# Attention on one core: turning the next pair's queries and keys in steps 1 and 2, in one head's banks

## The chip, the cores and the metric

One core of a Trainium2 chip runs the whole kernel. The metric is the time of the kernel on the device in microseconds. Each engine (TensorE for products and transposes, VectorE, ScalarE, GpSimd, and SyncE, which issues the DMAs here) runs its own list of instructions in order; semaphores tie them together.

## The reference

Three parts follow each other: attention with a bias from relative positions, a bilinear layer, and a mixture of eight experts with one expert per token. The change touches the attention part only (batch 4, 8 heads, 576 positions, head dimension 64):

```python
scores = (1/8) * q @ k.T                       # 576 x 576 for each of 4 x 8 heads
bias = relu(x * w1 + b1) @ w2                  # x from |i - j| and i; one 576 x 576 table per head
attn = exp(scores + bias - max) ; attn /= attn.sum(-1) + 1e-9
out = attn @ v
x = moe(out)   # (x @ a) * (x @ b) @ w3 @ w_out, then the eight experts
```

## The kernel before

The kernel has four stages, one after another: the bias table, attention (about 120 to 412 us of the span), the bilinear layer, and the experts. In attention a pair is two heads of one batch entry; there are 16 pairs (`PAIRS`), numbered `n`, with `e` = 0 or 1 for the head. Pair 0 is written out by itself, then a hardware loop runs seven times over two pairs (odd and even ones), and pair 15 is written out again. The 576 queries of a pair are five tiles (`QT`), of 128 rows for tiles 0 to 3 and 64 for tile 4; in tile 4 both heads share the 128 partitions, so it is one unit instead of two. A pair is worked in five steps, `qt` = 0 to 4, and each engine has its own list for a step, written out by hand in a function `pair`.

The work is spread over steps as a pipeline. In step `qt` of a pair:

- TensorE turns (transposes) the normalised probabilities of tile `qt` (`turn`, lines 646, 649, 655), multiplies some key tiles of a finished group of queries with the values (`mix`, lines 692, 696, 700; the table `MIX` says which), and makes the scores three tiles ahead (`scores`, line 630, and line 636 for tile 4). "Later" tiles run on into the next pair: in step 2 the scores are those of tile 0 of the next pair.
- VectorE forms the reciprocals of the row sums one tile ahead (`sums`, lines 582 and 584), adds the bias to the scores two tiles ahead and takes the row minimum (`add_bias`, line 561), first for head 0, then for head 1, and copies its half of the turned probabilities out of PSUM (`keep`, line 571, and 574 to 576 for tile 4).
- ScalarE copies the other half (`keep`, lines 510, 512) and takes the exponentials two tiles ahead with their sums (`exp`, line 503), and moves finished outputs (`out`, line 519).
- GpSimd normalises the probabilities one tile ahead (`norm`, lines 474 to 480).

The scores live in `psS`, four PSUM banks: `psS[:, 0]` is two banks for head 0 and `psS[:, 1]` two for head 1. Scores of tile `qt + 3` may be written once the bias addition of tile `qt + 2` has read the same banks (the semaphore `biased`). Tile 4's scores of both heads lie in `psS[:, 0]`.

Queries and keys come from memory untransposed. `prep` (TensorE, line 615) turns one head of the next pair: 14 transposes of half tiles into the banks of that head in `psS`; then ScalarE copies the upper halves out (`prep_up`, lines 495 and 496) and VectorE the lower ones (`prep_low`, lines 547 and 548). Before the change all of this happens in step 0 of a pair for both heads: `prep` of head 0 into head 0's banks, of head 1 into head 1's, between the turn and the mixing, and the scores of step 0 wait for both copies.

SyncE issues loads in a hand-written order, one loop turn per pair of heads `c` over the four batch entries `b`: `load` (queries and keys, twelve DMAs, waits until the turning two pairs before is done), `load_values` (waits for a `mix`), and `next_bias` (the bias of one query tile for the next two heads, waits for the last use of the old one).

Of the kernel before, what the change touches and what calls it, by code (L numbers as in the profile page):

```python
# [362 lines left out]
def attention_stage(nc, a, sem, sb):  # L363
# [28 lines left out]
    upper_x, mixed, o_ev = sem("upper_x"), sem("mixed"), sem("o_ev")  # L392


    MIX = {0: (1, 1, (0, 1)), 1: (1, 1, (2, 3)), 2: (1, 1, (4,)), 3: (0, 0, (0, 1, 2)), 4: (0, 0, (3, 4))}
    DONE = {2: (1, 1), 4: (0, 0)}

    NORMS = 2 * (QT - 1) + 3
# [22 lines left out]
    with nc.Block() as block:  # L421
        @block.sync
        def _(sp):
            def load(b, c):
                n = c * B + b
                if not (isinstance(n, int) and n < 2):
                    sp.wait_ge(prep_tr, n * 2 - 2)
                load_qk(sp, a, b, c, b % 2)

            def load_values(b, c):  # L430
                n = c * B + b
                if not (isinstance(n, int) and n < 2):
                    sp.wait_ge(mixed, n * 2 - 2)
                load_v(sp, a, b, c, b % 2)

            def next_bias(c, qt):
                sp.wait_ge(biased, (c * (B * QT) - QT + qt + 1) * 2)
                load_bias(sp, a, c, qt)


            load(1, 0)
            load_values(1, 0)
            load(2, 0)
            load(3, 0)
            with sp.Fori(1, H // 2) as c:
                for b in range(3):
                    load(b, c)
                    if b < 2:
                        load_values(b + 2, c - 1)
                    for qt in ((), (0, 1), (2, 3, 4))[b]:  # L450
                        next_bias(c, qt)
                load_values(0, c)
                load(3, c)
                load_values(1, c)
            load_values(2, H // 2 - 1)
            load_values(3, H // 2 - 1)
            sp.wait_ge(prep_tr, PAIRS * 2)
            for f in range(EARLY):
                load_w_tile(sp, a, f)
# [28 lines left out]

        @block.scalar
        def _(act):  # L490
            def prep_up(n, par, e):

                act.wait_ge(prep_tr, n * 2 + e + 1)
                up = psS[:, e, 0:512].rearrange("p (t i) -> p t i", i=HQ)
                act.activation(q4[:, par, e, 0:5 - e, 0, :], up[:, 0:5 - e, :], ACT.Copy, scale=-SCALE)
                act.activation(k4[:, par, e, e:3, 0, :], up[:, 5:8 - e, :], ACT.Copy).then_inc(qk_up, 1)

            def exp(n, par, qt, e):
                if e == units(qt):
                    return  # L500
                w = (par + qt) % 2
                act.wait_ge(biased, n * 2 * QT + 2 * qt + e + 1)
                act.activation(t[:, w, e, :], t[:, w, e, :], ACT.Exp, bias=tmin[:, w, e:e + 1], scale=-1.0,  # L503
                               accum_out=rsum[:, w, e:e + 1]).then_inc(exped, 2 // units(qt))

            def keep(n, par, qt):

                act.wait_ge(turned, n * 2 * QT + 2 * qt + 2)
                if qt < QT - 1:
                    act.activation(pt[:, par, :, qt * P:qt * P + HQ], psAX.rearrange("p (k q) -> p k q", q=HQ), ACT.Copy).then_inc(ptA_ok, 1)  # L510
                else:
                    act.activation(pt[:, par, 0:QT - 1, qt * P:S], psA[:, 0:(QT - 1) * HQ].rearrange("p (k q) -> p k q", q=HQ), ACT.Copy).then_inc(ptA_ok, 1)

            def out(n, grp):

                c0, c1 = GROUPS[grp]
                act.wait_ge(mixed, n * 2 + grp + 1)
                hold(act, a.passed)
                act.activation(xT[:, ds(n * S + c0, c1 - c0)], psO[:, 0:c1 - c0], ACT.Copy).then_inc(o_ev, 1)  # L519

            def pair(n, par, first=False, last=False):
                for qt in range(QT):
                    keep(n, par, qt)
                    if qt < QT - 2 or not last:
                        exp(*later(n, par, qt, 2), 0)
                    if qt == 0 and not last:
                        prep_up(n + 1, 1 - par, 0)
                        prep_up(n + 1, 1 - par, 1)
                    if qt < QT - 2 or not last:
                        exp(*later(n, par, qt, 2), 1)  # L530
                    if qt in DONE and not (first and qt == 2):
                        out(n - DONE[qt][0], DONE[qt][1])
            for e in range(2):
                prep_up(0, 0, e)
            for qt in range(2):
                for e in range(2):
                    exp(0, 0, qt, e)
            run_pairs(act, pair)
            out(PAIRS - 1, 1)

        @block.vector
        def _(dve):
            def prep_low(n, par, e):

                dve.wait_ge(prep_tr, n * 2 + e + 1)
                low = psS[:, e, 512:1024].rearrange("p (t i) -> p t i", i=HQ)
                dve.tensor_scalar(q4[:, par, e, 0:4 + e, 1, :], low[:, 0:4 + e, :], -SCALE, None, ALU.mult)
                dve.tensor_copy(k4[:, par, e, 0:2 + e, 1, :], low[:, 5:7 + e, :]).then_inc(qk_low, 1)

# [36 lines left out]
            def pair(n, par, first=False, last=False):  # L586
                for qt in range(QT):
                    more, most = qt < QT - 1 or not last, qt < QT - 2 or not last
                    if more:
                        sums(*later(n, par, qt, 1))  # L590
                    if most:
                        add_bias(*later(n, par, qt, 2), 0)
                        add_bias(*later(n, par, qt, 2), 1)
                    keep(n, par, qt)
                    if qt == 0 and not last:
                        for e in range(2):
                            prep_low(n + 1, 1 - par, e)
            for e in range(2):
                prep_low(0, 0, e)
            for qt in range(2):  # L600
                for e in range(2):
                    add_bias(0, 0, qt, e, first=True)
# [2 lines left out]

        @block.tensor
        def _(pe):
            def prep(n, par, e):

                up, low = slice(0, HQ), slice(HQ, P)  # L610
                half = (up, low)[e]

                def turned_half(rows, z, raw):
                    at = rows.start // HQ * 512 + z * HQ
                    return pe.transpose(psS[:, e, at:at + HQ], raw, a.ident[rows, rows])

                for t in range(4):
                    for rows in (up, low):
                        turned_half(rows, t, qraw[rows, par, e * 4 + t, :, :].rearrange("p w d -> p (w d)"))
                turned_half(half, 4, qraw[half, par, 8, :, :].rearrange("p w d -> p (w d)"))  # L620
                for t in range(2):
                    for rows in (up, low):
                        turned_half(rows, 5 + t + (e if rows is low else 0), kraw[rows, par, e * 2 + t, :])
                turned_half(half, 5 if e else 7, kraw[half, par, 4, :]).then_inc(prep_tr, 1)
# [79 lines left out]
            def pair(n, par, first=False, last=False):  # L704
                for qt in range(QT):
                    turn(n, par, qt, first and qt == 0)
                    back, grp, tiles = MIX[qt]
                    if qt == 0 and not last:
                        pe.wait_ge(qk_in[1 - par], ((n + 1) // 2 + 1) * 16 * QK_LOADS)
                        for e in range(2):  # L710
                            pe.wait_ge(biased, (n * QT + qt + 2) * 2 + e + 1)
                            hold(pe, a.passed)
                            prep(n + 1, 1 - par, e)
                    if not (first and back):
                        mix(n - back, 1 - par if back else par, grp, tiles)
                    if qt < QT - 3 or not last:
                        for e in range(2):
                            if qt == 0 and not last:
                                pe.wait_ge(qk_up, (n + 1) * 2 + e + 1)
                                pe.wait_ge(qk_low, (n + 1) * 2 + e + 1)  # L720
                            else:

                                pe.wait_ge(biased, (n * QT + qt + 2) * 2 + e + 1)
                            scores(*later(n, par, qt, 3), e)
            pe.wait_ge(qk_in[0], 16 * QK_LOADS)
            for e in range(2):
                prep(0, 0, e)
            for qt in range(3):
                for e in range(2):
                    if qt == 0:  # L730
# [732 lines left out]
```

## Time and profile before

| | us |
|---|---|
| time, median of 3 runs (1049.33 to 1049.62) | 1049.57 |
| the profiled execution | 1047.77 |
| its span, first to last instruction | 1045.9 |
| TensorE busy | 954.3 (91%) |
| VectorE busy | 482.9 (46%) |
| ScalarE busy | 445.2 (43%) |
| GpSimd busy | 318.8 (30%) |
| granted clock of TensorE, mean | 0.970 |

In the rows below PE is TensorE, PEld its weight loads, DVE VectorE, ACT ScalarE, POOL GpSimd and SPq the queue of SyncE; L615 is line 615 of the kernel. All times count from the start of the span. Pair 9 (289.74 to 307.07 us) is used for most rows; the pairs between 152 and 393 us repeat each other, odd ones like pair 9 and even ones like the pair after it.

### The profile page before, as it was taken

To read this page: it belongs to the slowest core of one execution; us is meant where nothing else is said; L and a number is where in the kernel's file an instruction comes from. 1 tells how busy PE (TensorE), PEld (TensorE's weight loads), DVE (VectorE), ACT (ScalarE), POOL (GpSimd) and SP (SyncE) were. 2 spreads that over 40 slices of the span, in tenths; PEclk is the share of its full clock that TensorE was granted. 3 is DMA by queue.
4 is the path that set the end of the run, shared out by engine and by line. 5 is a ranking of instruction groups with operands and counts; after the bars stand their busy time and mean duration, and the time that the engine had idled before them with its cause. 6 is when DMAs were issued, how large, how long until landed. Compare 5 with 4: busy or idle time off the path is not lost. (4 is left out here: it accounts for less than half of the span.)

```text
span 1045.9 us, 20652 instructions
## 1 busy us (share of the span) xinstructions
PE 954.3 (91%) x6821; PEld 756.3 (72%) x6822; DVE 482.9 (46%) x1085; ACT 445.2 (43%) x869; POOL 318.8 (30%) x361
## 2 busy tenths in 40 slices
PE   2899779999999998999999999999369999999996
PEld 0355556666666666989898989898358787888874
DVE  7878467777776775521212121211771515511123
ACT  3667266676676764412121212121342525522233
POOL 5000066666666663202020202011412212221221
PEclk8999889999999999999999999999689999999999
DMA  7442633534525222200000000040073514521111
GB/s 220 159 167 105 200 87 87 160 83 101 136 57 155 71 58 58 71 31 1 31 0 30 0 27 3 20 171 20 11 263 129 199 50 133 202 93 40 40 37 30
DMA packets 109796, 92.42 MB, mean 88 GB/s; under 512 B 66685, under 2 KB 84221, under 8 KB 109759
## 3 DMA queue, kind: packets, MB, share of 16 engines
q1 hardware_dynamic: 106238, 81.19, 25.3%
q0 software_dynamic: 3520, 10.75, 3.1%
q8 instruction: 21, 0.34, 0.1%
q14 instruction: 17, 0.13, 0.0%
HBM read 71.58 MB, written 21.12 MB: 89 GB/s over the span
## 5 line engine op out<-in xcount | busy, mean ns | idle before, releaser
L474 POOL TENSOR_TENSOR prob<-t,rinv 128x576 f32<-128x576 f32 x128 | 144.1, 1147 | 194.2 <-DVE rinv L584 165.5
L808 POOL TENSOR_TENSOR hlo<-prod,hhi 128x384 fp32r<-128x384 f32 x48 | 49.0, 1022 | 255.6 <-ACT hhi L827 255.6
L561 DVE CUSTOM_DVE_ANT_1 t<-psS,bias_t 128x576 f32<-128x576 f32 x144 | 104.8, 761 | 22.0 <-issue 8.5
L503 ACT ACTIVATE t<-t,tmin 128x576 f32<-128x576 f32 x144 | 110.4, 769 | 7.6 <-DVE tmin L561 6.3
L866 DVE TENSOR_TENSOR prod<-left,psS 128x384 f32<-128x384 f32 x48 | 26.6, 554 | 157.2 <-PE psS L919 157.2
L1279 DVE TENSOR_TENSOR htl<-psTO,hth 128x512 fp32r<-128x512 f32 x42 | 28.9, 691 | 145.8 <-ACT hth L1157 145.8
L630 PE MATMUL psS<-k,q 64*128 64x288 f32 x512 | 83.5, 446 | 6.6 <-DVE tmin L561 5.3
L919 PE MATMUL psS<-xhi,whi 128*128 128x384 f32 x384 | 83.2, 337 | 2.2 <-DVE xhi L853 2.2
L919 PE MATMUL psS<-xhi,wlo 128*128 128x384 f32 x384 | 82.9, 337 | 0.0
L919 PE MATMUL psS<-xlo,whi 128*128 128x384 f32 x384 | 82.0, 335 | 0.0
L692 PE MATMUL psTO<-pt,vraw 128*64 128x320 f32 (+1 forms) x512 | 76.0, 418 | 1.4 <-ACT xT L519 0.7
L510 ACT ACTIVATE pt<-psTO 128x640 f32<-128x640 f32 x64 | 45.1, 705 | 64.6 <-PE psTO L655 64.6
L630 PEld LDWEIGHTS psS<-k,q 64*128 64x128 f32 x512 | 45.8, 194 | 36.7 <-issue 18.0
L827 ACT ACTIVATE hhi<-prod 128x384 fp32r<-128x384 f32 x48 | 25.2, 526 | 108.3 <-DVE prod L866 108.3
L646 PEld LDWEIGHTS psTO<-ident,prob 64*128 64x128 f32 x656 | 53.3, 141 | 23.6 <-issue 15.6
L919 PEld LDWEIGHTS psS<-xhi,whi 128*128 128x128 f32 x384 | 68.2, 189 | 2.3 <-DVE xhi L853 2.3
L919 PEld LDWEIGHTS psS<-xhi,wlo 128*128 128x128 f32 x384 | 68.6, 189 | 0.0
L919 PEld LDWEIGHTS psS<-xlo,whi 128*128 128x128 f32 x384 | 68.3, 189 | 0.0
L186 ACT ACTIVATE hid<-bias_t,b1c 128x576 f32<-128x576 f32 (+17 forms) x72 | 50.2, 747 | 33.9 <-PE psS L279 33.2
L1267 DVE TENSOR_TENSOR ewl<-xT,ewh 128x1024 fp32r<-128x1024 f32 x44 | 51.3, 1221 | 28.8 <-ACT ewh L1142 28.1
L646 PE MATMUL psTO<-ident,prob 64*128 64x64 f32 x656 | 57.9, 226 | 4.2 <-POOL prob L474 1.8
L931 PE MATMUL psTO<-w3o_hi,hhi 128*128 128x512 f32 x144 | 57.1, 397 | 0.0
(187 smaller groups left out, 1915.2 us busy)
## 6 DMA issues: line engine op xcount, KB each, us to landing
xT<-in_moe_w SPq DMA_DIRECT2D x56, 512.0 KB, 5.7
bias_scratch<-bias_t SPq DMA_DIRECT2D x12, 886.5 KB, 3.8
qraw<-in_q SPq DMA_DIRECT2D x64, 128.0 KB, 2.3
bias_t<-bias_scratch SPq DMA_DIRECT2D x16, 288.0 KB, 2.7
x_scratch<-x SPq DMA_DIRECT2D x18, 256.0 KB, 2.0
kraw<-in_k SPq DMA_DIRECT2D x32, 128.0 KB, 2.2
vraw<-in_v SPq DMA_DIRECT2D x32, 128.0 KB, 2.3
bias_t<-bias_scratch SPq DMA_DIRECT2D x16, 256.0 KB, 3.7
```

Source lines behind the costliest of these rows:

```text
L186: act.activation(hid[:, m % 2, k, 0:n], dist[:, 0:n], ACT.Relu, bias=b1c[:, 0:1], scale=slope[:, r:r + 1]).then_inc(hid_act, 1)
L474: pool.tensor_tensor(prob[:, w, e * S:(e + 1) * S], t[:, w, e, :], rinv[:, w, e:e + 1].broadcast_to([P, S]), ALU.mult).then_inc(normed, 1)
L503: act.activation(t[:, w, e, :], t[:, w, e, :], ACT.Exp, bias=tmin[:, w, e:e + 1], scale=-1.0, accum_out=rsum[:, w, e:e + 1]).then_inc(expe ...
L510: act.activation(pt[:, par, :, qt * P:qt * P + HQ], psAX.rearrange("p (k q) -> p k q", q=HQ), ACT.Copy).then_inc(ptA_ok, 1)
L561: dve.tensor_tensor_reduce(out=t[:, w, e, :].rearrange("p (j a) -> p a j", a=2), in0=psS[:, e, :].rearrange("p (a j) -> p a j", a=2)[:, :, ...
L630: last = pe.matmul(psS[:, e, w * 512:w * 512 + HS], q2[rows, par, e, qt * P:(qt + 1) * P], k2[rows, par, e, at:at + HS], start=True, stop= ...
L646: return pe.transpose(psAX[:, z * HQ:(z + 1) * HQ], p[upper, at:at + P], a.ident[upper, upper])
L692: pe.matmul(psO[e * D:(e + 1) * D, 0:c1 - c0], vraw[:, par, kt, e, :], pt[:, par, e * (QT - 1) + kt, c0:c1], start=(kt == 0), stop=False)
L808: pool.tensor_tensor(hlo[:, f, :], prod[:, f % 2, :], hhi[:, f, :].bitcast(F32), ALU.subtract).then_inc(h_lo, 1)
L919: last = pe.matmul(o, w[:, i, k, f * P:(f + 1) * P], x[:, k, :], start=(z == 0), stop=(z == len(ops) - 1))
L931: last = pe.matmul(psX[:, s % 2, :], h[:, f, c], w[:, f, :], start=(z == 0), stop=(z == len(ops) - 1))
L1267: dve.tensor_tensor(wl[:, k, i, :], wraw[:, i, :], wh[:, k, i, :].bitcast(F32), ALU.subtract).then_inc(w_lo, 1)
```

## The change

The next pair's two heads are turned one after the other in different steps, both in the banks of head 1. Head 0 is turned in step 1, after the mixing, once both bias additions of that step's tile are through; the scores that follow in step 1 are those of tile 4 and lie in head 0's banks. Head 1 is turned in step 2, between the turn and the mixing, once head 0's copies are out. ScalarE copies head 0 after both exponentials of step 1 and head 1 after the one of step 2; VectorE copies after its `keep` of the same steps. Step 0 then has none of it, and its scores wait for `biased` as elsewhere. One tile of mixing moves from step 1 to step 2. SyncE issues the five bias tiles of the next heads before, not around, the load of queries and keys that waits for a turning. At the start, pair 0's own heads still use a pair of banks each (`room=e`).

```diff
-    MIX = {0: (1, 1, (0, 1)), 1: (1, 1, (2, 3)), 2: (1, 1, (4,)), 3: (0, 0, (0, 1, 2)), 4: (0, 0, (3, 4))}
+    MIX = {0: (1, 1, (0, 1)), 1: (1, 1, (2,)), 2: (1, 1, (3, 4)), 3: (0, 0, (0, 1, 2)), 4: (0, 0, (3, 4))}
...
                     if b < 2:
                         load_values(b + 2, c - 1)
-                    for qt in ((), (0, 1), (2, 3, 4))[b]:
-                        next_bias(c, qt)
+                    if b == 1:
+                        for qt in range(QT):
+                            next_bias(c, qt)
...
-            def prep_up(n, par, e):
+            def prep_up(n, par, e, room=1):
...
-                up = psS[:, e, 0:512].rearrange("p (t i) -> p t i", i=HQ)
+                up = psS[:, room, 0:512].rearrange("p (t i) -> p t i", i=HQ)
...
-                    if qt == 0 and not last:
-                        prep_up(n + 1, 1 - par, 0)
+                    if qt == 2 and not last:
                         prep_up(n + 1, 1 - par, 1)
                     if qt < QT - 2 or not last:
                         exp(*later(n, par, qt, 2), 1)
+                    if qt == 1 and not last:
+                        prep_up(n + 1, 1 - par, 0)
...
                     keep(n, par, qt)
-                    if qt == 0 and not last:
-                        for e in range(2):
-                            prep_low(n + 1, 1 - par, e)
+                    if qt in (1, 2) and not last:
+                        prep_low(n + 1, 1 - par, qt - 1)
...
-                    return pe.transpose(psS[:, e, at:at + HQ], raw, a.ident[rows, rows])
+                    return pe.transpose(psS[:, room, at:at + HQ], raw, a.ident[rows, rows])
...
                     back, grp, tiles = MIX[qt]
-                    if qt == 0 and not last:
-                        pe.wait_ge(qk_in[1 - par], ((n + 1) // 2 + 1) * 16 * QK_LOADS)
-                        for e in range(2):
-                            pe.wait_ge(biased, (n * QT + qt + 2) * 2 + e + 1)
-                            hold(pe, a.passed)
-                            prep(n + 1, 1 - par, e)
+                    if qt == 2 and not last:
+                        pe.wait_ge(qk_up, (n + 1) * 2 + 1)
+                        pe.wait_ge(qk_low, (n + 1) * 2 + 1)
+                        hold(pe, a.passed)
+                        prep(n + 1, 1 - par, 1)
                     if not (first and back):
                         mix(n - back, 1 - par if back else par, grp, tiles)
+                    if qt == 1 and not last:
+
+                        pe.wait_ge(qk_in[1 - par], ((n + 1) // 2 + 1) * 16 * QK_LOADS)
+                        pe.wait_ge(biased, (n * QT + qt + 2) * 2 + 2)
+                        hold(pe, a.passed)
+                        prep(n + 1, 1 - par, 0)
                     if qt < QT - 3 or not last:
                         for e in range(2):
-                            if qt == 0 and not last:
+
+                            pe.wait_ge(biased, (n * QT + qt + 2) * 2 + e + 1)
+                            if qt == 2:
                                 pe.wait_ge(qk_up, (n + 1) * 2 + e + 1)
                                 pe.wait_ge(qk_low, (n + 1) * 2 + e + 1)
-                            else:
-
-                                pe.wait_ge(biased, (n * QT + qt + 2) * 2 + e + 1)
                             scores(*later(n, par, qt, 3), e)
```

## Rows read from the trace of the kernel before

**Rows 1.** Timeline of TensorE: start us, us, what; first turns of pairs 1 and 15.
```profile
152.29 0.22 PE L646 MATMUL psTO<-ident,prob 64*128 64x64 f32 x1
...
392.91 0.24 PE L646 MATMUL psTO<-ident,prob 64*128 64x64 f32 x1
```

**Rows 2.** Waits of TensorE, 152.29 to 392.91 us: us in total, times, longest.
```profile
PE psS L615 <- DVE tmin L561: 11.1, 14, 1.0
PE psS L630 <- DVE tmin L561: 3.2, 14, 0.2
```

**Rows 3.** Pair 9 by steps: length; busy PE, PEld, DVE, ACT, POOL; clock, DMA.
```profile
289.74:295.16 5.42, 4.47 (x64) 3.20 (x64) 4.04 (x14) 3.85 (x11) 2.57 (x3) 1.00 0.16 38
295.16:297.82 2.66, 2.66 (x36) 1.40 (x32) 1.92 (x5) 1.76 (x4) 1.93 (x2) 1.00 0.36 92
297.82:300.73 2.91, 2.68 (x38) 2.09 (x36) 1.84 (x6) 2.18 (x6) 1.89 (x2) 1.00 0.58 139
300.73:304.44 3.71, 3.57 (x40) 2.42 (x38) 2.50 (x9) 2.38 (x6) 2.79 (x4) 1.00 0.39 89
304.44:307.07 2.63, 2.63 (x28) 1.80 (x26) 2.21 (x8) 1.96 (x6) 2.25 (x2) 1.00 0.00 0
```

**Rows 4.** Timeline of TensorE in pair 9, transposes of probabilities left out.
```profile
291.54 0.49 PE L615 MATMUL psS<-ident,qraw 64*128 64x64 f32 x9 [0.94 <-DVE tmin L561]
...
292.86 1.30 PE L692 MATMUL psTO<-pt,vraw 128*64 128x320 f32 x8
...
294.09 1.24 PE L630 MATMUL psS<-k,q 64*128 64x288 f32 x8
...
297.18 0.71 PE L636 MATMUL psS<-k,q 64*64 64x288 f32 x8
...
299.66 1.24 PE L630 MATMUL psS<-k,q 64*128 64x288 f32 x8 [0.23 <-DVE tmin L561]
...
301.92 1.51 PE L692 MATMUL psTO<-pt,vraw 128*64 128x256 f32 x12
```

**Rows 5.** Timeline of VectorE in pair 9 and at the start of pair 10.
```profile
290.63 0.76 DVE L561 CUSTOM_DVE_ANT_1 t<-psS,bias_t 128x576 f32<-128x576 f32 x1 [0.39 <-issue]
...
295.04 0.76 DVE L561 CUSTOM_DVE_ANT_1 t<-psS,bias_t 128x576 f32<-128x576 f32 x1 [0.36 <-PE psS L630]
...
295.72 0.77 DVE L561 CUSTOM_DVE_ANT_1 t<-psS,bias_t 128x576 f32<-128x576 f32 x1
...
307.69 0.76 DVE L561 CUSTOM_DVE_ANT_1 t<-psS,bias_t 128x576 f32<-128x576 f32 x1 [0.17 <-issue]
```

**Rows 6.** Timeline of ScalarE in pair 9.
```profile
292.26 0.44 ACT L495 ACTIVATE q<-psS 128x320 f32<-128x320 f32 x1
...
292.97 0.38 ACT L495 ACTIVATE q<-psS 128x256 f32<-128x256 f32 x1
...
301.90 0.70 ACT L510 ACTIVATE pt<-psTO 128x640 f32<-128x640 f32 x1 [1.01 <-PE psTO L655]
302.50 0.77 ACT L503 ACTIVATE t<-t,tmin 128x576 f32<-128x576 f32 x1
...
303.26 0.76 ACT L503 ACTIVATE t<-t,tmin 128x576 f32<-128x576 f32 x1
303.93 0.19 ACT L503 ACTIVATION_READ_ACCUMULATOR t<-t,tmin 128x1 f32 x1
```

**Rows 7.** Timeline of GpSimd in pair 9: one tile's normalisation, both heads.
```profile
294.84 2.25 POOL L474 TENSOR_TENSOR prob<-t,rinv 128x576 f32<-128x576 f32 x2 [2.17 <-DVE rinv L584]
```

**Rows 8.** A stretch of pair 0, columns as in rows 3.
```profile
137.00:140.00 3.00, 2.99 (x26) 2.33 (x26) 1.61 (x5) 1.15 (x4) 1.37 (x2) 0.50 0.59 145
```

**Rows 9.** Timeline of TensorE in pair 0: the scores of step 0 begin.
```profile
137.01 0.85 PE L630 MATMUL psS<-k,q 64*128 64x288 f32 x2 [1.04 <-ACT k L496]
```

**Rows 10.** Timeline of SyncE's queue: first and last of twelve loads of one pair.
```profile
258.74 0.94 SPq L333 DMA_DIRECT2D qraw<-in_q  x2
...
265.27 0.41 SPq L338 DMA_DIRECT2D kraw<-in_k  x1
```

More of the change, by code:

```diff
@@ L533, in _ @@
             for e in range(2):
-                prep_up(0, 0, e)
+                prep_up(0, 0, e, room=e)
             for qt in range(2):
@@ L542, in _, with prep_low @@
         def _(dve):
-            def prep_low(n, par, e):
+            def prep_low(n, par, e, room=1):
                 dve.wait_ge(prep_tr, n * 2 + e + 1)
-                low = psS[:, e, 512:1024].rearrange("p (t i) -> p t i", i=HQ)
+                low = psS[:, room, 512:1024].rearrange("p (t i) -> p t i", i=HQ)
                 dve.tensor_scalar(q4[:, par, e, 0:4 + e, 1, :], low[:, 0:4 + e, :], -SCALE, None, ALU.mult)
@@ L594, in pair @@
                     keep(n, par, qt)
-                    if qt == 0 and not last:
-                        for e in range(2):
-                            prep_low(n + 1, 1 - par, e)
+                    if qt in (1, 2) and not last:
+                        prep_low(n + 1, 1 - par, qt - 1)
             for e in range(2):
-                prep_low(0, 0, e)
+                prep_low(0, 0, e, room=e)
             for qt in range(2):
@@ L607, in _, with prep @@
         def _(pe):
-            def prep(n, par, e):
+            def prep(n, par, e, room=1):
                 up, low = slice(0, HQ), slice(HQ, P)
@@ L707, in pair @@
                     back, grp, tiles = MIX[qt]
-                    if qt == 0 and not last:
+                    if qt == 2 and not last:
[3 more added lines that the diff above has]
+                        prep(n + 1, 1 - par, 1)
+                    if not (first and back):
+                        mix(n - back, 1 - par if back else par, grp, tiles)
+                    if qt == 1 and not last:
                         pe.wait_ge(qk_in[1 - par], ((n + 1) // 2 + 1) * 16 * QK_LOADS)
+                        pe.wait_ge(biased, (n * QT + qt + 2) * 2 + 2)
+                        hold(pe, a.passed)
+                        prep(n + 1, 1 - par, 0)
+                    if qt < QT - 3 or not last:
                         for e in range(2):
                             pe.wait_ge(biased, (n * QT + qt + 2) * 2 + e + 1)
-                            hold(pe, a.passed)
-                            prep(n + 1, 1 - par, e)
-                    if not (first and back):
-                        mix(n - back, 1 - par if back else par, grp, tiles)
-                    if qt < QT - 3 or not last:
-                        for e in range(2):
-                            if qt == 0 and not last:
+                            if qt == 2:
                                 pe.wait_ge(qk_up, (n + 1) * 2 + e + 1)
                                 pe.wait_ge(qk_low, (n + 1) * 2 + e + 1)
-                            else:
-                                pe.wait_ge(biased, (n * QT + qt + 2) * 2 + e + 1)
                             scores(*later(n, par, qt, 3), e)
@@ L726, in _ @@
             for e in range(2):
-                prep(0, 0, e)
+                prep(0, 0, e, room=e)
             for qt in range(3):
```

## The prediction, on record before the changed kernel was built

> **What bounds the kernel now.** I read the profile from the outside in. TensorE is busy for 91% of the span, and all that the change touches lies in the attention stage: pair 1's first turn starts at 152.29 us and pair 15's at 392.91 us, so 14 pairs take 240.62 us, 17.187 us each [rows 1]. The waits of TensorE in that stretch come next [rows 2]. Only two kinds are of size: 11.1 us in 14 waits ahead of the turning of queries and keys (line 615), released by VectorE's line 561, and 3.2 us in 14 waits ahead of scores (line 630), released by the same line. So TensorE sets the pace except for about 1 us per pair. Third, the five steps of pair 9 [rows 3]: they last 5.42, 2.66, 2.91, 3.71 and 2.63 us. Step 0 holds both turnings and is twice as long as the others; TensorE is busy for 4.47 of its 5.42 us. The granted clock is 1.00 in all five, which is 2.4 GHz.
>
> What happens in step 0 [rows 4, 5, 6]: TensorE has finished step 0's turn and needs the banks of head 0 for the turning; VectorE frees them when the bias addition that starts at 290.63 ends (291.39), and the turning starts at 291.54, a lag of 0.15 us after 0.94 us of idling. Then come the turning of both heads (291.54 to 292.86, 1.32 us), the mixing of two tiles (1.23 us to the scores at 294.09), and the scores. On ScalarE the copies of the turned halves stand between two exponentials (292.26 to about 293.4). That delays the second exponential, with it the row sums on VectorE, and the next bias addition, at 295.04.
>
> **The change part by part.** Nothing is added or removed in arithmetic: 28 transposes, 4 copies on ScalarE, 4 on VectorE per pair, as before. What moves is the order. I number times from the start of head 0's turning and walk round the loop that would be the longest.
>
> *Step 0* loses the turnings (1.32 us) and the wait ahead of them (0.94, 0.68 in every second pair). TensorE does turn, mix, scores in 3.1 us and arrives early in step 1: turn, then only one tile of mixing (half of 1.23 = 0.62 us). *Step 1* is where a wait is added: head 0 is turned in the banks of head 1, so TensorE waits until VectorE has added the bias to the second head's scores of query tile 3. Queued behind that wait on TensorE are the turning, the scores of the last query tile and all of step 2. That this wait is real follows from a sum: from the start of step 0's turn, TensorE has work for 0.78 + 1.23 + 1.07 + 0.79 + 0.62 = 4.5 us, while the other engines need 0.1 (the row sums start that long after the turn) + 3.22 (one round, below) + 2.14 = 5.5 us. So 0.9 to 1.0 us of idling is not removed, only moved from step 0 to step 1.
>
> The loop, piece by piece:
> - TensorE from the turning of head 0 to the turn of step 3: turning of one head 0.66 (half of 1.32), scores of the last tile 0.64 (297.18 to the end of step 1 at 297.82), turn of step 2 with the last tile's mixing 1.54 (from 297.82 to the scores at 299.66, less the 0.23 idle and the 0.07 by which neighbours overlap), 0.66 for head 1, 0.62 for the tile of mixing moved into step 2, scores 1.07 (294.09 to 295.16) [rows 3, 4]. Two new waits stand between the turn and head 1's turning. The trace has no such place. Its nearest rows are the mixing that follows the transposes at 292.86 without a gap, although it waits for two semaphores, and the mixing at 301.92, some 0.13 us after where it would have followed without waits; in some pairs that is 0.3. Below zero it can't be, as the order is fixed. I take 0.13, as both are waits behind a turn. Sum 5.32 us.
> - From turn of step 3 to row sums: the turn 0.86, lag 0.04, ScalarE's copy 0.60 (301.90 to 302.50), exponentials 0.76 and 0.85 with the read of the accumulator (302.50, 303.26, end 304.12), lag 0.03 [rows 6]. Sum 3.14.
> - One round of VectorE and ScalarE: row sums and reciprocal 0.54 to the bias addition, 0.80 to the exponential, 0.76 + 0.85 + 0.05: 3.00 us. The next round is 3.22 in odd pairs, since the bias addition starts 0.22 later there (idle 0.39 at 290.63, against 0.17 at 307.69 in the even pair) [rows 5], and 3.10 in even pairs, where ScalarE's copy of the turned probabilities comes last.
> - From row sums to free banks: 0.54 + 0.68 + 0.77 + 0.15 = 2.14 [rows 4, 5]. The first term is a choice: the addition at 295.04 shows 0.36 idle, but its releaser is TensorE's scores, which come over a microsecond earlier now; others of its kind show 0.17. Ends 0.17 and 0.36, taken 0.17.
>
> Sum: 5.32 + 3.14 + 3.00 + 3.22 + 2.14 = 16.82 us in odd and 16.70 in even pairs, mean 16.76, against 17.187: 0.43 us per pair, 6.0 us over the 14 pairs.
>
> *What hides the copies.* Head 0's copies on ScalarE (0.71 us for both [rows 6]) start when the exponential behind the freed bank ends, 0.85 after the turning's start, and are seen at 1.7; TensorE wants the banks again after 0.66 + 0.64 + 0.84 + 0.13 = 2.3. That is 0.6 us of cover. VectorE stands idle for head 0's turning and delays its row sums by some 0.4 us, but normalisation on GpSimd (2.25 us [rows 7]) then ends 1.1 us before the turn of step 3 wants it. Head 1's copies have the mixing of two tiles (1.32 us) as cover, and 0.5 us to spare. The 0.23 us ahead of scores in step 2 [rows 4] goes, as the bias addition before it is now over 1 us early.
>
> *Pair 0* has no mixing in its first steps and runs its scores at half clock (granted clock 0.50, 137 to 140 us [rows 8]). There the scores of step 0 wait 1.04 us for a copy on ScalarE [rows 9], behind about 1.2 us of turning: at most 2.2 us come out. ScalarE's copies between the exponentials cost about 1.0 us of the chain, and the other losses carry over as in the loop. I take 1.1 us, ends 0 and 2.2.
>
> *SyncE.* Loads of queries and keys wait for the turning and so start about 5 us later in a pair (by the step lengths of the walk); twelve issues take 7 us (258.74 to 265.68 [rows 10]) and are needed more than a pair (17 us) after that. The bias loads of tiles 2 to 4 now stand ahead of one such load instead of behind it, so they do not inherit its delay; those of tiles 0 and 1 stand behind one that starts 5 us later and ends near the next pair's start, where over 10 us remain to their use. Cost nothing; if that cover were gone, VectorE would wait for a load, but only where the heads change, three times in the kernel.
>
> Total 6.0 + 1.1 = 7.1 us. The profiled execution took 1047.77 us with a span of 1045.9; it would be 1040.7 and 1038.8. The median of the runs shown is 1.8 us above the profiled one, so by it 1042.5.
>
> **The rivals.** *A, the idling is moved and more comes with it.* If the bias addition of step 1 keeps its 0.36 gap (+0.19), the waits behind the turn cost 0.3 (+0.17), and none of the rest shrinks, the loop is 17.1 us: 14 x 0.07 = 1 us, plus 0.5 of pair 0, gives 1048. For it: four chained waits per pair, each with a lag of 0.15 or so. Against: the long loop has no ScalarE copies of turned halves in it any more.
>
> *B, slower: the copies of head 0 come too late.* Place: TensorE's new wait in front of head 1's turning, with step 2's mixing and scores behind it. It decides once the copies are seen later than 2.3 us after the turning's start; my estimate is 1.7. From there each 0.1 us is lost in 14 pairs. At 3.0 us the loop is 17.46: 14 x 0.27 = 3.8 us slower, less 1.1, so 1052.3. For it: ScalarE works in order and the copies stand behind an exponential that itself waits for the freed bank. Against: 0.6 us of cover in a machine whose pairs repeat within 0.03 us.
>
> *C, slower: the clock.* The granted clock stays at 1.00 with 0.94 us of idling in each pair [rows 3, 4]; pair 0 shows 0.50 for comparison [rows 8], and there the eight products of scores take 2.3 us in place of 1.24, by the same timeline. With four wide ones per pair, two pairs at half clock would eat the gain, four give 1059. The Trainium skill's page "TensorE: Matmul & The Clock Gate", section "A second HAM failure mode: psum-queue depth-cycling", says that short idle stretches between bursts as TensorE cycles through PSUM can let the clock swing between its levels. By that rule the change would matter here only if its idling were worse than today's, and the trace does not bear it out so far, since 1.00 is held.
>
> *D, nothing:* the loads or another part set the pair and it stays at 17.19: 1049.6. The waits of rows 2 speak against it.
>
> **How the numbers follow.** Forecast (loop 16.6 to 16.95 us, 1040 to 1045.5) 0.66; a faster case with pair 0 at its bound and no gaps reaches 1040. A 0.20, half of it faster by more than 0.2%; B 0.07; C 0.04; D 0.03. A change of 0.2%, 2.1 us, is about what measuring this kernel can tell from none. Faster 0.66 + 0.10 = 0.76; same 0.10 + 0.03 = 0.13; slower 0.11. The range 1040 to 1048.3 takes in the forecast and most of A.
>
> **What would show it.** Right: TensorE's waits ahead of line 615 stay near 0.9 us per pair, now in step 1 and released by the second bias addition; step 0 lasts 3.1 to 3.2 us, step 1 about 3.6, step 2 about 4.0; no wait of size ahead of head 1's turning or ahead of the scores at line 630; odd and even pairs differ by 0.1; the exponentials of step 0 stand side by side. Wrong: a wait of line 615 or 630 on a copy of queries or keys (B), a clock below 1.00 after 152 us (C), pairs of 17.1 us or more with the idling in step 1 above 1.2 us (A).

## The result, and the profile after

The changed kernel takes 1036.84 us (median of 5 runs, 1035.27 to 1039.48), the kernel before 1049.33 us in the runs beside it; the ratio is 0.9893, with a 95% interval of 0.9879 to 0.9908. Once more in a later job (e6_changed) the ratio was 0.989 (0.9872 to 0.9909). So the kernel became faster by 9.7 to 12.7 us. The forecast was 7.1 us and the range ended at 1040.0: right in direction, too small in size. The profiled execution took 1035.27 us, with a span of 1033.5.

The waits of TensorE between the first turns of pairs 1 and 15 (us in total, times, longest; line 616 is what was 615), which answer to [rows 2]:

```profile
PE psS L616 <- DVE tmin L563: 9.0, 14, 0.7
```

Of the two kinds of before one is left: 9.0 us instead of 11.1 ahead of the turning, and nothing ahead of scores. The stretch itself, by its first and last start in TensorE's timeline:

```profile
150.44 0.22 PE L647 MATMUL psTO<-ident,prob 64*128 64x64 f32 x1
...
382.12 0.24 PE L647 MATMUL psTO<-ident,prob 64*128 64x64 f32 x1
```

That is 231.68 us for 14 pairs, 16.549 each, against 17.187 [rows 1]; the forecast had 16.76. Pair 9 by its five steps, columns as in [rows 3]:

```profile
282.78:286.01 3.23, 3.17 (x37) 1.97 (x36) 2.38 (x7) 2.61 (x8) 2.25 (x2) 1.00 0.40 91
286.01:289.51 3.50, 2.82 (x46) 1.71 (x44) 2.92 (x9) 2.67 (x8) 2.25 (x2) 1.00 0.00 0
289.51:293.42 3.91, 3.87 (x57) 2.97 (x54) 2.71 (x11) 2.52 (x7) 3.18 (x3) 1.00 0.23 52
293.42:296.85 3.43, 3.38 (x40) 2.34 (x38) 2.18 (x7) 2.21 (x5) 1.51 (x3) 1.00 0.49 120
296.85:299.47 2.62, 2.62 (x28) 1.76 (x26) 2.24 (x8) 1.96 (x6) 2.25 (x2) 1.00 0.42 104
```

Step 0 went from 5.42 to 3.23 us, steps 1 and 2 grew from 2.66 and 2.91 to 3.50 and 3.91, step 3 shrank from 3.71 to 3.43. The idling is now in step 1 (2.82 busy of 3.50). TensorE's timeline in pair 9, which answers to [rows 4]:

```profile
288.26 0.49 PE L616 MATMUL psS<-ident,qraw 64*128 64x64 f32 x9 [0.68 <-DVE tmin L563]
...
288.87 0.71 PE L637 MATMUL psS<-k,q 64*64 64x288 f32 x8
...
290.47 0.46 PE L616 MATMUL psS<-ident,qraw 64*128 64x64 f32 x8
...
291.11 0.76 PE L693 MATMUL psTO<-pt,vraw 128*64 128x320 f32 x4
...
292.35 1.24 PE L631 MATMUL psS<-k,q 64*128 64x288 f32 x8
```

Head 0 is turned at 288.26 after 0.68 us of idling, head 1 at 290.47 and the scores of step 2 follow at 292.35, both without a wait that the profile shows. ScalarE's timeline around head 0:

```profile
288.29 0.77 ACT L504 ACTIVATE t<-t,tmin 128x576 f32<-128x576 f32 x1
288.96 0.19 ACT L504 ACTIVATION_READ_ACCUMULATOR t<-t,tmin 128x1 f32 x1
289.05 0.42 ACT L496 ACTIVATE q<-psS 128x320 f32<-128x320 f32 x1
289.37 0.33 ACT L497 ACTIVATE k<-psS 128x192 f32<-128x192 f32 x1
```

And VectorE's over the same time:

```profile
288.03 0.09 DVE L563 DVE_READ_ACCUMULATOR2_ANT tmin<- 128x1 f32 x1
288.03 0.69 DVE L573 COPY pt<-psTO 128x512 f32<-128x512 f32 x1
288.98 0.42 DVE L549 TENSOR_SCALAR q<-psS 128x256 f32<-128x256 f32 x1 [0.26 <-PE psS L616]
```

The bank is free at 288.12, and TensorE starts 0.14 us later. The copies are out at 289.70, 1.44 us after the turning's start, and TensorE wants them at 290.4. VectorE stands idle 0.26 us for the turning.

### The profile page after: what moved, and what is told of

Read it like the earlier page. It is cut to its first block and busy times, and to the rows that moved or that the text cites. A ratio compares the mean times of both kernels' runs of the same rounds, so it can differ in the third digit from the quotient of the medians.

```text
span 1033.5 us, 20652 instructions
## 1 busy us (share of the span) xinstructions
PE 951.3 (92%) x6821; PEld 753.9 (73%) x6822; DVE 481.4 (47%) x1085; ACT 443.4 (43%) x869; POOL 319.8 (31%) x361
## 3 DMA queue, kind: packets, MB, share of 16 engines
q0 software_dynamic: 3520, 10.75, 3.1%
## 5 line engine op out<-in xcount | busy, mean ns | idle before, releaser
L693 PE MATMUL psTO<-pt,vraw 128*64 128x320 f32 (+1 forms) x512 | 79.3, 420 | 1.7 <-ACT xT L520 0.7
L631 PEld LDWEIGHTS psS<-k,q 64*128 64x128 f32 x512 | 45.3, 191 | 29.8 <-issue 16.2
L647 PE MATMUL psTO<-ident,prob 64*128 64x64 f32 x656 | 55.3, 225 | 2.4 <-POOL prob L475 1.8
```

Of the source, the lines that this page charges most:

```text
L631: last = pe.matmul(psS[:, e, w * 512:w * 512 + HS], q2[rows, par, e, qt * P:(qt + 1) * P], k2[rows, par, e, at:at + HS], start=True, stop= ...
L647: return pe.transpose(psAX[:, z * HQ:(z + 1) * HQ], p[upper, at:at + P], a.ident[upper, upper])
L693: pe.matmul(psO[e * D:(e + 1) * D, 0:c1 - c0], vraw[:, par, kt, e, :], pt[:, par, e * (QT - 1) + kt, c0:c1], start=(kt == 0), stop=False)
```

## The experiments

**Undo the loads' order.** SyncE issues the bias of tiles 2 to 4 behind a load of queries and keys again; all else as changed.

```diff
-                    if b == 1:
-                        for qt in range(QT):
-                            next_bias(c, qt)
+                    for qt in ((), (0, 1), (2, 3, 4))[b]:
+                        next_bias(c, qt)
```

> The changed kernel with SyncE's order as before: the bias of tiles 2 to 4 of the next heads behind the load of queries and keys that waits for a turning. Three times in the kernel. Theory (the reorder was needed): that load starts about 8.4 us into the pair, takes 7 us to issue, and the bias of tile 2 lands about 21 us after the pair's start, when VectorE wants it after 17.3: a wait of about 3.5 us three times, 1044 to 1048 us. Rival (covered all the same): 1036 to 1038 us and no wait on a DMA in VectorE's list.

Measured: 1049.08 us (10 runs), ratio 1.0006 (0.9993 to 1.0018). The longest of VectorE's waits between 152 and 390 us that it has and the changed kernel has not:

```profile
DVE t L562 <- DMA bias_t<-bias_scratch: 10.6, 3, 3.6
```

One of the three in its timeline of VectorE:

```profile
204.48 0.76 DVE L562 CUSTOM_DVE_ANT_1 t<-psS,bias_t 128x576 f32<-128x576 f32 x1 [3.52 <-DMA bias_t<-bias_scratch]
```

The waits are those of the theory, three of 3.5 us, and they cost all that the rest of the change brings: attention ends at 410.15 us, as before, 10.95 us later than in the changed kernel (399.20). The time is 1 us above the expected range.

**The loads' order alone,** put into the kernel before (the same lines the other way round).

> The kernel before with only SyncE's part of the change: all five bias loads ahead of the load of queries and keys. Theory: the order of loads is worth nothing by itself, since before the change the turning came early enough for both orders; only together with the later turning does it avoid the waits that e4_bias_behind shows (10.6 us of VectorE on loads). 1048 to 1050 us, attention ends at 410.0 us. Rival (the order of loads is a gain of its own, for example by less contention): 1 us or more faster, pairs shorter than 17.19 us.

Measured: 1048.34 us, ratio 0.9994 (0.9984 to 1.0005), attention ends at 410.19 us. Nothing by itself. The two runs together show that this part of the change is neither an addition nor a gain: it is a condition. The later turning moves a load behind which the bias would have stood.

**Undo the table of mixing.**

```diff
-    MIX = {0: (1, 1, (0, 1)), 1: (1, 1, (2,)), 2: (1, 1, (3, 4)), 3: (0, 0, (0, 1, 2)), 4: (0, 0, (3, 4))}
+    MIX = {0: (1, 1, (0, 1)), 1: (1, 1, (2, 3)), 2: (1, 1, (4,)), 3: (0, 0, (0, 1, 2)), 4: (0, 0, (3, 4))}
```

> The changed kernel with the table of mixing undone: two tiles of mixing in step 1, one in step 2. Theory (the pair is as long as the loop through the turning of head 0, the turn of step 3, ScalarE, VectorE and back to the freed bank; 16.55 us): the second tile fills TensorE's 0.63 to 0.68 us of idling ahead of head 0's turning, and TensorE's part of the loop loses half of 1.24 us, less about 0.17 us in which the last scores of step 2 now wait for head 1's copies. Pairs of about 16.1 us, time about 1031.5 us (1036.8 less 14 x 0.37). Rival 1 (the pair is bound by the sum of TensorE's work, and the place of a tile does not matter): 1036 to 1038 us. Rival 2 (the tile was needed as cover of head 1's copies): the wait ahead of scores is 0.6 us or more and the time 1037 us or slower.

Measured: 1032.61 us, ratio 0.9842 (0.9813 to 0.987). Pairs of 16.16 us (turning of pair 1 at 158.04, of pair 14 at 368.15, 13 pairs). TensorE's waits from 152 to 380 us are down to this:

```profile
PE psS L616 <- DVE tmin L563: 0.9, 5, 0.2
```

The tile went into the idling and out of the loop, as the theory says; both rivals fall. The pair length was foretold within 0.06 us. The turning of pair 1 comes at 158.04 instead of 155.94, but this is no loss of pair 0: in this execution, the slowest of the four, TensorE starts the attention stage that much later (first turning of all at 126.33 instead of 124.28), ahead of anything that the edit touches, and from there pair 0 takes 31.7 us in both kernels. Over 14 pairs the edit is worth 5.4 us and the medians differ by 4.2; the bilinear stage takes 1.4 us longer here, for which see the last run of this section.

**Scores ahead of the turning.** The scores of the last tile, in step 1, stand in front of the wait and the turning of head 0 and wait for the first head's bias addition alone; the same lines behind the turning are gone.

```diff
+                    if qt < QT - 3 or not last:
+                        for e in range(2):
+                            pe.wait_ge(biased, (n * QT + qt + 2) * 2 + (0 if qt == 1 else e) + 1)
...
+                            scores(*later(n, par, qt, 3), e)
                     if qt == 1 and not last:
                         pe.wait_ge(qk_in[1 - par], ((n + 1) // 2 + 1) * 16 * QK_LOADS)
                         pe.wait_ge(biased, (n * QT + qt + 2) * 2 + 2)
                         hold(pe, a.passed)
                         prep(n + 1, 1 - par, 0)
```

> The changed kernel with step 1's scores of the last tile moved ahead of the turning of head 0; they need only the first head's bank, so they wait for its bias addition alone. Theory (loop): the 0.61 us of scores goes into the idling ahead of the turning and leaves the loop; head 0's copies, seen 1.59 us after the turning's start, are then wanted after 1.53 us, so some 0.1 us of wait appears ahead of head 1's turning. Pairs of about 16.0 us, 14 x 0.53 = 7.4 us less than 1036.8: about 1029.4 us. Rival 1 (TensorE's sum of work binds): no change, 1036 to 1038. Rival 2 (the copies come too late without that cover): waits of over 0.6 us ahead of head 1's turning and no gain or a loss.

Measured: 1032.02 us, ratio 0.9841 (0.9815 to 0.9868): the fastest kernel of the study, and faster than both. Pairs of 16.14 us, no wait of TensorE between 152 and 380 us, attention ends at 393.57 us. Head 0 and head 1 are turned 1.55 us apart, in TensorE's timeline:

```profile
220.51 0.52 PE L616 MATMUL psS<-ident,qraw 64*128 64x64 f32 x9
...
222.06 0.46 PE L616 MATMUL psS<-ident,qraw 64*128 64x64 f32 x8
```

Expected were 16.0 us; two different edits both stop at 16.15. The median is 4.8 us below that of the changed kernel, 2.6 us less than the 7.4 expected.

**Both at once.**

> The changed kernel with both earlier edits: two tiles of mixing in step 1, and the last tile's scores ahead of head 0's turning. e1_old_mix and e2_scores_first both came to pairs of 16.15 us with next to no idling on TensorE. Theory (TensorE's own sum of work binds at about 16.1 us, and the loop is no longer the bound): nothing more to gain; head 1's copies lose their cover, a wait of 0.1 to 0.4 us ahead of scores in step 2; pairs of 16.2 to 16.4 us, 1033 to 1036 us. Rival (the loop still binds and each tile taken out of it counts): pairs of 15.7 us, 1026 us.

Measured: 1037.17 us, ratio 0.9904 (0.9885 to 0.9923), in the same job as e6_changed with 1036.09. Pairs of 16.49 us, a little above the expected 16.2 to 16.4, and the time is 1 us above its range. TensorE's waits from 152 to 380 us:

```profile
PE psS L631 <- ACT k L497: 5.5, 14, 0.4
```

One place in its timeline:

```profile
226.46 0.51 PE L631 MATMUL psS<-k,q 64*128 64x288 f32 x2 [0.39 <-ACT k L497]
```

So at 16.15 us it is no longer the loop that binds but TensorE's own list: the two kernels that stop there have next to no wait left on TensorE. A tile taken from behind head 1's turning only uncovers that head's copies. The rival of 15.7 us falls.

**Mixing ahead of head 1's turning** (the call of `mix` in step 2 stands in front of the two waits and `prep(n + 1, 1 - par, 1)`).

> The changed kernel with step 2's mixing ahead of head 1's turning instead of behind it. Measures the cover of head 1's copies. Theory (loop and cover): ScalarE finishes head 1's copies about 0.3 us after TensorE wants to write the second head's scores; in the loop that is 0.25 us per pair: pairs of 16.8 us, 1040 us. Rival 1 (the copies have room anyway): 1036 to 1038 us, no wait. Rival 2 (the copies are seen over 1 us late, as ScalarE works in order): 1048 us or slower, and the granted clock falls below 1.00 as in e3_copy_late.

Measured: 1042.85 us, ratio 0.9943 (0.9926 to 0.9959). Pairs of 16.96 us where 16.8 were expected, and 3 us above the expected time, as the wait is 0.4 us and not 0.25; it is on VectorE's copy, not ScalarE's. It stands so among TensorE's waits:

```profile
PE psS L631 <- DVE k L550: 5.2, 13, 0.4
```

And in its timeline:

```profile
230.97 0.51 PE L631 MATMUL psS<-k,q 64*128 64x288 f32 x2 [0.40 <-DVE k L550]
```

The 0.4 us of wait lengthen the pair by 0.41 us. The cover that the table of mixing gives to head 1's copies is real.

**The slower rival, made to happen:** ScalarE copies head 0 only in step 2.

```diff
                     keep(n, par, qt)
+                    if qt == 2 and not last:
+                        prep_up(n + 1, 1 - par, 0)
...
-                    if qt == 1 and not last:
-                        prep_up(n + 1, 1 - par, 0)
```

> The changed kernel with ScalarE's copy of head 0 moved from the end of step 1 to behind the copy of the turned probabilities in step 2. Prices the slower rival of the prediction: copies later than TensorE wants them. Theory (loop): the copies are seen at 2.0 us after the turn of step 2 has begun instead of ahead of its end, TensorE waits about 1.4 us ahead of head 1's turning, and all of it is lost: pairs of 17.95 us, 1036.8 + 14 x 1.4 = about 1056.5 us. Rival (there is slack in the rest of the pair that takes it up, or TensorE's sum of work binds): under 1045 us.

Measured: 1067.1 us, ratio 1.0169 (1.0121 to 1.0217), 10 us slower than expected. The wait is as foretold, 1.44 us, but something else follows it. The timeline of TensorE in its profiled execution (1070.03 us) at head 1's turning:

```profile
235.82 0.46 PE L616 MATMUL psS<-ident,qraw 64*128 64x64 f32 x8 [1.44 <-ACT k L497]
...
236.46 1.26 PE L693 MATMUL psTO<-pt,vraw 128*64 128x320 f32 x4
237.50 1.07 PE L697 MATMUL psTO<-pt,vraw 128*64 128x256 f32 x4
...
238.72 0.85 PE L631 MATMUL psS<-k,q 64*128 64x288 f32 x2
```

Two stretches around it, columns as in [rows 3]:

```profile
234.00:237.00 3.00, 1.56 (x26) 1.09 (x24) 1.80 (x5) 2.44 (x7) 2.25 (x2) 0.93 0.00 0
237.00:240.00 3.00, 3.00 (x18) 1.95 (x16) 0.55 (x4) 0.56 (x2) 2.17 (x3) 0.50 0.44 98
```

The granted clock falls to 0.50, 1.2 GHz, for some 3 us after two idle stretches (0.68 and 1.44 us) with transposes and the last tile's scores between them, and four products of mixing take 1.26 us instead of 0.76. This happens in every second pair from the third on: pairs of 18.04 us, 1.5 us longer than in the changed kernel, alternate with pairs of 19.5 us, mean 18.71 instead of the expected 17.95. Idling of this size does not decide it by itself. The pairs between idle for 0.63 and 1.44 us and stay at 1.00, and so does pair 1, with 0.73 and 1.44:

```profile
217.79 0.46 PE L616 MATMUL psS<-ident,qraw 64*128 64x64 f32 x8 [1.44 <-ACT k L497]
...
218.43 0.76 PE L693 MATMUL psTO<-pt,vraw 128*64 128x320 f32 x4
```

The four executions spread from 1062.57 to 1071.38 us, the two shorter ones with a mean granted clock of 0.962 and 0.964, the two longer ones with 0.956. The Trainium skill's page "TensorE: Matmul & The Clock Gate", section "A second HAM failure mode: psum-queue depth-cycling", says that short idle stretches between bursts can make the clock swing; this trace agrees in every second pair (0.50 against 1.00). The 0.68 us of idling in each pair, as in the changed kernel, left 1.00.

**The changed kernel once more.**

> The changed kernel once more, beside the others of this job, to size its gain and the spread of what lies outside attention. The attention stage ends 10.8 us earlier than before in the two traces (399.20 against 410.00 us), the rest of the span took 635.9 us before and 634.3 us after. If the rest is noise, the ratio is near 0.9897 (10.8 of 1049.3) and the rest of this trace lies between 634 and 637 us; if the change also shortens the rest, it is 0.988 or less and the rest again 634.3 us or below.

Measured: 1036.09 us, ratio 0.989. Attention ends at 399.98 us, the rest takes 634.2 us again: neither of the two outcomes cleanly, since the ratio lies between them. From the first turning of the stage to its end, attention takes 285.7 us before and 274.9 us in both traces of the changed kernel: 10.8 us shorter. The traces of all runs show where the rest comes from. The first 37.8 us of the bilinear stage in the kernel before, columns as in [rows 3]:

```profile
412.20:450.00 37.80, 37.78 (x205) 37.27 (x206) 20.62 (x27) 14.79 (x30) 8.22 (x8) 0.95 0.30 85
```

The same stretch in the changed kernel:

```profile
401.40:439.20 37.80, 37.78 (x211) 36.90 (x212) 21.93 (x27) 14.79 (x30) 8.23 (x8) 1.00 0.30 85
```

And in e6_changed:

```profile
402.20:440.00 37.80, 37.80 (x211) 36.94 (x212) 21.91 (x27) 14.76 (x30) 8.23 (x8) 1.00 0.30 85
```

The same stage does 211 products in the time of 205 where the granted clock stays at 1.00. In the kernel before the clock is low only at the start, 0.70 from 412.22 to 415.22 us and 0.73 in the three after it, and 1.00 from there on. From its first product to the last of the gates the stage takes 322.8 to 322.9 us where the clock holds and 324.3 to 324.4 otherwise. In the ten traces there is no value between: the six with 0.95 or 0.96 (before, e7, e4, e1, e2, e3; starts at 412.2, 412.4, 412.4, 398.3, 395.8, 433.9 us) and the four with 1.00 (changed, e6, e8, e5; 401.4, 402.2, 400.8, 409.5). TensorE idles 2.2 us ahead of the stage in all of them.

## Why the prediction was right in direction and too small

The sum of the change can be closed in the profiled executions, 12.4 us between the two spans: pairs 1 to 14 gave 14 x 0.638 = 8.9 us (forecast 6.0), pair 0 gave 152.29 - 150.44 = 1.85 us (forecast 1.1), the bilinear stage 1.5 us (not in the forecast), the rest 0.1. The forecast of 7.1 us thus lacks 2.9 in the pairs, 0.75 in pair 0, and the 1.5 and 0.1 outside attention.

- *What bounds the kernel, and where the idling goes:* right. The wait was moved to step 1, released by the second head's bias addition, and holds 0.68 us in pair 9 (forecast 0.9 to 1.0). Of the two sums behind that forecast, the other engines' came out (282.78 to 288.26 = 5.48 us, forecast 5.5); TensorE's own work ahead of the wait was 4.80 us and not 4.5, with 0.93 instead of 0.78 from the turn of step 0 to its mixing and 0.76 instead of 0.62 for the single tile. This sets the idling, not the length of the loop.
- *The loop:* the right one, by e1 and e2: taking a tile or the scores out of it shortened the pair by 0.38 and 0.39 us, which a pair bound by TensorE's sum alone would not do; where a wait was added to TensorE's leg, at its end (e5) or in its middle (e3), the pair grew. Its legs outside TensorE came out as summed: 3.14 us from the turn of step 3 to the row sums (293.42 to 296.56), 3.00 for the next round, 3.22 for the other in odd and 3.06 in even pairs (forecast 3.22 and 3.10), 2.13 from there to the turning.
- *The step that failed is TensorE's leg of the loop:* forecast 5.32 us, measured 288.26 to 293.42 = 5.16, and 5.13 in the pair before. A half of the turning is 0.61 and 0.64 us, not 0.66, since the old 1.32 held a short wait between the heads: the second one started at 292.22, 0.15 us after the bias addition that freed its banks, and so 0.68 us after the first. The mixing of tiles 3 and 4 together takes 1.24 us, where two single rows had been added to 1.32. And the gap behind the turn was at most 0.12. Each is under a tenth of a microsecond; with the even round they make about 0.21 us per pair, 2.9 us over 14 pairs, half of the forecast gain for the pairs.
- *Pair 0:* its term was mis-sized, 1.85 against 1.1, with the half clock carried over from before. The scores of step 0 now follow the turn directly and run at full clock:

```profile
134.78 1.26 PE L631 MATMUL psS<-k,q 64*128 64x288 f32 x8
```

Before they had started at 137.01 at half clock [rows 8, 9]. The half clock has not left pair 0, though. TensorE now waits 2.08 us ahead of head 0's turning, and the clock is low in the stretch behind it:

```profile
139.31 0.49 PE L616 MATMUL psS<-ident,qraw 64*128 64x64 f32 x9 [2.08 <-DVE tmin L563]
...
140.00:143.00 3.00, 3.00 (x42) 2.44 (x44) 2.29 (x8) 1.87 (x6) 2.00 (x2) 0.60 0.22 60
```

No run takes the clock and the order of work in pair 0 apart, so what made up the missing 0.75 us is not shown.

- *SyncE's part at nothing:* right as a sum, but its cover was worth 10.6 us of waits, which I had left without a price; e4 gives it.
- *The rivals:* A did not come; the gap at the bias addition was 0.16 to 0.17, the end I had taken. B did not come either. Its price is as stated, every tenth of wait a tenth of pair (0.40 against 0.41 in e5; 1.44 against 1.49 in e3 in its pairs at full clock), and so is its cover of 0.6 us: the copies were out 1.44 us after the turning's start, with the lag of 0.15 about 1.6 (forecast 1.7), and TensorE wanted the banks at 2.2 (forecast 2.3). C was judged only as a loss in the pairs, where the clock held at 1.00; it moved at the start of the bilinear stage instead, as a gain, and in pair 0. D fell with the pair length.
- *The range:* its lower end, 1040 us, had pair 0 at its bound of 2.2 us and the loop without the gap of 0.13, that is 16.63 us or 7.8 us over 14 pairs, 10.0 us together. The pairs gave 8.9 us and pair 0 1.85, 10.75 together, since the loop came out at 16.549 us; so attention alone went past that end, and nothing outside attention was allowed for.

What stays open: how clock and order share in pair 0, and why the clock at the start of the bilinear stage holds in some kernels. All ten have the same 2.2 us of idling ahead of it, and neither an early nor a late start decides. No run moved that start alone, so the 1.5 us are shown as a matter of the clock, but not as a matter of the change.

## What to carry to other kernels

When a step is moved to another place of a software pipeline, write down the longest loop after the move and time its pieces from rows that have the same neighbours; pieces added from single rows each carry a gap that a joined group doesn't have, and over many rounds these add up: here to 2.9 us of the 5.3 that the forecast lacked. A wait that is moved and not removed can still be a gain, if the new loop has less in it; what is then independent of the freed resource (here scores in the other bank) belongs into the wait. And follow every load whose trigger is the moved step: what stands behind it in the queue has to go ahead of it, or the gain is gone.

## What the runs showed of the hardware

In e3_copy_late the granted clock fell to 0.50 for about 3 us in every second pair, behind an idle stretch of 1.44 us that came 3.6 us after one of 0.65 to 0.70. Six such pairs of 19.5 us instead of 18.04 cost some 9 us in the profiled execution, on top of the waits; the pairs between, with 0.63 and 1.44 us, stayed at 1.00. Behind the 0.94 us in a pair of the kernel before it never fell. At the start of the bilinear stage the clock either dips (0.95 over 37.8 us) or not (1.00), and that is 1.4 to 1.6 us, of the size of a small optimisation; traces of two kernels should be compared there before a difference is put down to an edit. VectorE's results were seen by TensorE 0.14 to 0.15 us after the end in the profile (288.12 to 288.26). The Trainium skill's page "Perfetto Trace Analysis", section "Per-engine timelines", explains such a lag: the reported end of an instruction lies before the point at which its semaphore is visible to the other engines.
